# Two weight tensors of the second stage moved by 128 and 64 bytes in SBUF

## The diff under test

A tile of 32 floats a partition is put ahead of `wi_h`, and the filler `over_att` behind `stage_b` is cut by as much. A tile of 16 floats is put ahead of `wq_h`, and one of 112 floats behind `wq_l`. So `wi_h`, `wi_l` and the staging tile `stage_b` begin 128 bytes later, `wq_h` and `wq_l` 64 bytes later, and what lies behind `wq_l` (the streamed `g2` and `y2` tiles among it) 512 bytes later. No instruction is added or taken away.

```diff
     win = ctx
+    ahead_wi = sb("ahead_wi", [P, 32], F32, win)
     wi_h = sb("wi_h", [P, KT, FF2], F32R, win)
     wi_l = sb("wi_l", [P, KT, FF2], F32R, win)
     stage_b = sb("stage_b", [P, 2, SW], F32, win)
-    over_att = sb("over_att", [P, 64])
+    over_att = sb("over_att", [P, 64 - 32])
...
     w3_own.close()
+    ahead_wq = sb("ahead_wq", [P, 16])
     wq_h = sb("wq_h", [P, NF2, DM], F32R)
     wq_l = sb("wq_l", [P, NF2, DM], F32R)
+    behind_wq = sb("behind_wq", [P, 128 - 16])
```

## The computation

```python
x = attention(r, k, v, w, u)          # recurrent state per head, 3072 x 384
x = ((x @ w1) * (x @ w2)) @ w3 @ w_out       # stage one
h = x @ w_in                                 # stage two, first product, 384 -> 2048
g = h * np.cos(h)
out = g @ w_out2                             # stage two, second product, 2048 -> 384
```

## Baseline

| | before |
|---|---|
| median of 3 runs | 790.72 us (790.38 to 790.94) |
| the profiled execution | 790.51 us |
| span of its trace | 789.0 us |
| PE busy (matmuls) | 782.7 us, 99% |
| PE weight loads busy | 674.3 us, 85% |
| VectorE, ScalarE, GpSimd busy | 427.4, 376.4, 347.1 us |

### One profiled run, no edit

One profiled execution on the slowest core, in us unless ns is written; L12 is line 12 of the kernel. 1 busy time (PEld: TensorE's weight loads), 2 busy tenths in 40 slices (PEclk: granted clock), 3 DMA queues, 4 the chain that ended last, 5 costly groups with the idle time before them and its releaser, 6 DMA issues.

```text
span 789.0 us, 15799 instructions
## 1 busy us (share of the span) xinstructions
PE 782.7 (99%) x6500; PEld 674.3 (85%) x6500; DVE 427.4 (54%) x639; ACT 376.4 (48%) x647; POOL 347.1 (44%) x278
## 2 busy tenths in 40 slices
PE   8999999999999999999999999999999999999998
PEld 6999999888998888998888888888888888888886
DVE  7998555543645433123388555546554554654553
ACT  4634222222222222223367667656665765665664
POOL 2647766556566553212134434334333442433432
PEclk9999999999999999999999999999999999999999
DMA  8775345342434321202221010000001001001001
GB/s 330 273 242 153 114 146 153 90 144 79 125 119 144 89 88 29 74 7 73 61 80 41 2 41 0 1 23 19 1 1 40 1 1 40 1 1 40 1 1 40
DMA packets 47594, 57.32 MB, mean 73 GB/s; under 512 B 21793, under 2 KB 34210, under 8 KB 47522
## 3 DMA queue, kind: packets, MB, share of 16 engines
q1 hardware_dynamic: 34898, 45.83, 18.0%
q10 hardware_dynamic: 12624, 10.49, 4.2%
HBM read 46.86 MB, written 9.44 MB: 71 GB/s over the span
## 4 chain that ended last, share of the span: by engine, by line
PE 95%; DVE 3%; issue 1%; ACT 0%; POOL 0%; DVEq 0%; POOLq 0%
PE p_h L1166 25%; PE p_acc L1166 13%; PE p_a L1166 13%; PE p_b L1166 13%; PE p_out L1387 8%; PE p_out L1384 8%; PE p_out L1383 8%; PE p_y L1206 2%; PE p_s L1190 2%; PE p_y L1202 1%; PE p_acc L1315 1%; DVE w3t_l L984 1%; PE p_kv L1194 1%; PE p_b L1322 0%; DVE kT_sc L881 0%
## 5 line engine op out<-in xcount | busy, mean ns | idle before, releaser
L628 POOL TENSOR_TENSOR g_l<-g,g_h 128x512 fp32r<-128x512 f32 x96 | 149.9, 1561 | 241.6 <-ACT g_h L816 241.6
L1115 DVE TENSOR_TENSOR g<-angle,p_h 128x512 f32<-128x512 f32 x96 | 65.8, 686 | 109.1 <-ACT angle L825 109.1
L492 POOL TENSOR_TENSOR g_l<-g,g_h 128x384 fp32r<-128x384 f32 (+1 forms) x56 | 71.6, 1279 | 119.3 <-ACT g_h L665 119.1
L1384 PE MATMUL p_out<-g_h,wq_h 128*128 128x512 f32 x288 | 112.0, 389 | 0.0
L1166 PE MATMUL p_h<-y_h,wi_l 128*128 128x512 f32 x288 | 112.0, 389 | 0.0
L1166 PE MATMUL p_h<-y_l,wi_h 128*128 128x512 f32 x288 | 112.0, 389 | 0.0
L1166 PE MATMUL p_h<-y_h,wi_h 128*128 128x512 f32 x288 | 112.0, 389 | 0.0
L1383 PE MATMUL p_out<-g_h,wq_l 128*128 128x512 f32 x288 | 112.0, 389 | 0.0
L816 ACT CAST g_h<-g 128x512 fp32r<-128x512 f32 x96 | 59.7, 622 | 67.4 <-PE p_out L1387 42.2
L660 ACT COPY g<-p_a 128x384 f32<-128x384 f32 (+1 forms) x56 | 29.4, 526 | 116.9 <-PE p_a L1166 115.2
L821 ACT ACTIVATE angle<-angle 128x512 f32<-128x512 f32 x96 | 60.6, 631 | 49.7 <-DVE angle L1125 49.7
(11 more groups left out here) (117 smaller groups left out, 1630.9 us busy)
## 6 DMA issues: line engine op xcount, KB each, us to landing
krT_raw<-in_kr_dims SPq DMA_DIRECT2D x24, 512.0 KB, 4.3
kr_raw<-in_kr_tokens SPq DMA_DIRECT2D x24, 384.0 KB, 5.0
v_raw<-in_v_tokens SPq DMA_DIRECT2D x24, 192.0 KB, 5.0
x_raw<-y_transposed SPq DMA_DIRECT2D x24, 192.0 KB, 2.5
out<-out_sb SPq DMA_DIRECT2D x17, 256.0 KB, 2.0
stage_b<-in_moe_w_in SPq DMA_DIRECT2D x8, 384.0 KB, 3.1
stage_b<-in_moe_w_out SPq DMA_DIRECT2D x8, 384.0 KB, 3.0
y_transposed<-yT ACTq DMA_DIRECT2D x24, 96.0 KB, 2.6
```

The lines of the kernel that those rows point to most:

```text
L492: nc.gpsimd.tensor_tensor(g1_l[:, n % 2, cols], g1[:, n % 2, cols], g1_h[:, n % 2, cols].bitcast(F32), ALU.subtract).then_inc(s_gl, 1)
L628: nc.gpsimd.tensor_tensor(g2_l[:, par, :], g2[:, par, :], g2_h[:, par, :].bitcast(F32), ALU.subtract).then_inc(s_g2l, 1)
L1115: nc.vector.tensor_tensor(g2[:, n % 2, :], angle[:, n % 2, :], p_h[n % 4][:, :], ALU.mult).then_inc(s_g2, 1)
L1384: mm(bank[t][:, :], wq_h[:, f, cols], g2_h[:, f % 2, :], start=False, stop=False)
```

## Timing with the edit

The edit cost 1.3% of the run time.

The changed kernel takes 800.67 us (median of 4 runs, 799.83 to 801.71) where the kernel before takes 790.55 us beside it. The ratio is 1.0127, with a 95% interval of 1.0115 to 1.0139: slower by 10.1 us. Among the runs of the experiments one, of the kernel with the first product's weights alone moved, took 1119.69 us at a mean granted clock of 0.655, and it is left out of that kernel's median and ratio.

A forecast was written before the change was run, and what follows sets the result against it. TensorE, busy all of the time at full clock in the middle of stage two, was taken to bound the kernel. The sum 1728 x 0 = 0 gave 790.7 us, with a range of 785.5 to 796.0 us.

The forecast's parts named there:

- the bound is the distance between matmuls: Middle of stage two: TensorE always busy, 0.226 us a matmul; the change can act only through the distance between matmuls.
- the sum: Stage two: 6 x 288 = 1728 distances from one matmul to the next, times 0, so no time added.
- a longer load could hide in the rest: Stage two: a weight load takes 188 ns, 38 less than the 226 to the next matmul; can grow by a fifth unseen.
- The hint that odd starts cost nothing: Attention's small products: `state` weights in 192-byte steps take 216 ns, `kT_sc` in 256-byte steps 221, so no penalty seen.
- The way to the other side that was named: Stage two: moved weights collide more with stream reads in SBUF, 3 ns a matmul, 5.2 us, 795.9 us; slower given 0.24.
- the streamed tiles' move by 512 bytes changes nothing: Stage two's streamed tiles begin 512 bytes later; taken to change nothing.

## Review

### Why the prediction was wrong

The main cause: TensorE loads the weights of the next matmul while it streams the columns of the present one, and in the change the two begin at different remainders by 256 bytes. That lengthens the distance between matmuls of stage two from 226.7 to 232.4 ns on average, 9.8 us over 1709 distances, in a stage where TensorE is never idle. With weights and streams of both products all moved by the same 128 bytes the time was 790.48 us, and with the weights alone moved by 128 it was 800.59 us. So the difference between the starts is the cause. That the reads collide inside SBUF is the likely reason, but it is argued and not shown: the trace has the distances and not the reads.

- The forecast was 790.7 us, with a range up to 796.0 us; measured were 800.67 us. That the bound is the distance between matmuls was right: 100 us of stage two hold 432 of them in place of 443, and TensorE is busy throughout.
- The step that failed is the sum, 1728 matmuls of stage two times 0 ns. It put the cost of the moved weights at nothing, since a weight load takes 188 of the 226 ns to the next matmul and a longer load could hide in the rest. The loads did not get longer at all: 187 to 189 ns after the change. What grew is the distance from one matmul to the next, by 5.7 ns, with the load still done 35 to 47 ns before its matmul starts. Slack of a load says whether it is done in time, and nothing of whether it holds up the matmul beside it.
- The hint that odd starts cost nothing, taken from the attention's small products (216 ns for weights in steps of 192 bytes, 221 ns in steps of 256), misled. The duration of one pipelined matmul isn't its cost, the two also differ in shape (48 and 64 columns of weights), and the question was not whether the weights' start is odd, but whether it differs from the stream's. Better hints stood in the same trace. In the prologue the weights `w3t` start at a multiple of 256 and their stream `wo` starts 128 bytes past one; 16 matmuls of 384 columns took 30.34 - 27.53 = 2.81 us, or 175.6 ns each. In stage one, where weights and stream both start at multiples, nine of 384 columns took 225.62 - 224.06 = 1.56 us, or 173.3 ns each. And after a burst of the attention a matmul of 512 columns took 232 ns for a while in place of 227.
- The way to the other side that was named, weight and stream reads that collide more by their addresses, is what the runs support in sign and condition, though the collision itself is not shown; it was priced at 3 ns a matmul, or 5.2 us. It measured 9.8 us / 1709 = 5.7 ns. The 3 ns came from no row, so the range should have been wider on this side; an estimate from the 232 ns after a burst would have been 5 ns and about 9 us.
- That the streamed tiles' move by 512 bytes changes nothing was right: with all weights moved by 256 bytes and the same 512 behind, the kernel took 790.59 us.

The lines of the prologue and of stage one that were better hints (timeline of TensorE, kernel before):

```profile
27.53 1.56 PE L1307 MATMUL p_acc<-wo_h,w3t_l 128*128 128x384 f32 x8
28.94 1.57 PE L1301 MATMUL p_acc<-wo_h,w3t_h 128*128 128x384 f32 x8
30.34 1.04 PE L1304 MATMUL p_acc<-wo_l,w3t_h 128*128 128x384 f32 x5
...
224.06 0.33 PE L1166 MATMUL p_b<-x_h,w_l 128*128 128x384 f32 x1
...
225.62 0.33 PE L1166 MATMUL p_acc<-g_h,w_l 128*128 128x384 f32 x1
```

The Trainium skill says on "TensorE: Matmul & The Clock Gate", in "Step-by-step: what each phase is for", that TensorE has two independent SBUF read ports, one for the stream and one for the weights, and: "Loading the next tile's weights doesn't steal SBUF read bandwidth from the running matmul." By that rule a load would leave the matmul beside it as fast wherever the two begin. The trace disagrees: the distances go from 226.7 to 232.4 ns by a change of addresses alone, and here the measurement decides. Whether the loss arises at a port or behind it no run here shows.

### What to carry to other kernels

Where TensorE streams without a gap, give weights and streams one remainder by 256 bytes; which one it is did not matter here for 0 and 128. Give products that alternate the same one, too: with weights and streams at 128 in one product and at 64 in the other the kernel still took 795.78 us. And a slow product costs its neighbour: with the first weights alone moved, the other product lost 3.2 ns a matmul as well. Read the cost of a matmul from the distance between starts, over nine or more in a row, and look for stretches of one trace where the same shape runs at two paces.

### What the runs showed of the hardware that was not expected

A matmul's pace depends on what ran before it. With operands that all start at multiples of 256, 512 columns took 232 ns for nine matmuls and more behind a burst of the attention, then 227 ns. Where the first weights alone were moved, a tile of the second product took 2.05 us and the next one 2.09 us. In the slow kernels single distances go both ways, from 224 to 242 ns but for one at the very end of some traces; on average they lose.

The size of the loss does not simply follow the difference. The second product took 232.9 ns with its weights 64 bytes past its streams (in the change), 232.4 ns with 128, 229.8 ns with its streams 64 past its weights, and 230.0 ns with no difference of its own beside a slow first product. How much of each is handed on by the first product was not separated.

The undisturbed pace seems to hold a fixed part too, by an estimate from two widths: 512 columns take 226.7 ns and 384 columns 173.3 ns, so 128 columns cost 53.4 ns; 512 columns by that rate are 213.6 ns, and about 13 ns a matmul remain. None of the offsets tried made the average smaller than 226.7 ns. As a move by 256 bytes cost nothing and one by 128 did, the period is 256 if it is a power of two at all. Offsets below 64 bytes, or others between 64 and 256 than those in the table, were not tried.
